# Causal attention before an MLP: the value products of a head pair in one group instead of two

**Profiler page.** One profiled execution on the slowest core, in us unless ns is written; L12 is line 12 of the kernel. 1 busy time (PEld: TensorE's weight loads), 2 busy tenths in 40 slices (PEclk: granted clock), 3 DMA queues, 4 the chain that ended last, 5 costly groups with the idle time before them and its releaser, 6 DMA issues.

```text
span 733.7 us, 12743 instructions
## 1 busy us (share of the span) xinstructions
PE 728.5 (99%) x4790; PEld 666.1 (91%) x4790; DVE 349.4 (48%) x782; ACT 289.9 (40%) x639; POOL 219.1 (30%) x192
## 2 busy tenths in 40 slices
PE   9999999999999999999999999999999999999998
PEld 8878888888899999999999999999988888888886
DVE  5647777777762403212212123024666566565653
ACT  5348778877872312212212122123322222222321
POOL 4847999999930990000000000000000000000000
PEclk9999999999999999999999999999999999999999
DMA  9799887787530364000000000005000000000001
GB/s 258 220 216 283 195 208 194 194 209 178 128 98 1 115 229 173 0 1 0 0 0 0 0 0 0 0 1 205 24 15 21 22 29 14 29 14 29 14 29 44
DMA packets 27787, 62.21 MB, mean 85 GB/s; under 512 B 5360, under 2 KB 13552, under 8 KB 27248
## 3 DMA queue, kind: packets, MB, share of 16 engines
q1 hardware_dynamic: 27760, 61.86, 30.0%
HBM read 45.38 MB, written 11.75 MB: 78 GB/s over the span
## 4 chain that ended last, share of the span: by engine, by line
PE 99%; ACT 0%; DVE 0%; issue 0%; POOL 0%; POOLq 0%
PE ps L698 27%; PE ps L761 14%; PE ps L816 13%; PE ps L790 13%; PE ps L623 6%; PE ps L655 5%; PE ps L548 5%; PE ps L597 3%; PE ps L598 3%; PE ps L799 2%; PE ps L668 1%; PE ps L606 1%; PE ps L605 1%; PE ps L676 1%; PE ps L532 1%; PE ps L544 0%
## 5 line engine op out<-in xcount | busy, mean ns | idle before, releaser
L522 POOL TENSOR_TENSOR st<-st,mhalf 128x1 f32<-128x1 f32 x18 | 9.9, 551 | 433.1 <-DVE st L1206 433.1
L698 PE MATMUL ps<-x_hi,wa_hi 128*128 128x384 f32 x384 | 128.7, 335 | 0.2 <-issue 0.2
L698 PE MATMUL ps<-x_hi,wa_lo 128*128 128x384 f32 x384 | 128.3, 334 | 0.0
L698 PE MATMUL ps<-x_lo,wa_hi 128*128 128x384 f32 x384 | 128.3, 334 | 0.0
L1128 DVE TENSOR_TENSOR ab<-a_sb,ps 128x384 f32<-128x384 f32 x48 | 26.6, 555 | 187.8 <-ACT a_sb L907 187.8
L874 ACT ACTIVATE prob<-prob,nmax 128x128 f32<-128x128 f32 (+2 forms) x144 | 83.0, 578 | 12.6 <-DVE nmax L1093 12.6
L907 ACT ACTIVATE a_sb<-ps 128x384 f32<-128x384 f32 x48 | 23.6, 492 | 124.9 <-PE ps L698 124.9
L698 PEld LDWEIGHTS ps<-x_hi,wa_hi 128*128 128x128 f32 x384 | 72.1, 188 | 0.5 <-issue 0.4
L698 PEld LDWEIGHTS ps<-x_lo,wa_hi 128*128 128x128 f32 x384 | 72.1, 188 | 0.0
L698 PEld LDWEIGHTS ps<-x_hi,wa_lo 128*128 128x128 f32 x384 | 72.1, 188 | 0.0
L761 PE MATMUL ps<-ab_hi,wo_lo 128*128 128x384 f32 x192 | 64.2, 334 | 0.0
(11 more groups left out here) (132 smaller groups left out, 1465.0 us busy)
## 6 DMA issues: line engine op xcount, KB each, us to landing
qraw<-qT SPq DMA_DIRECT2D x32, 288.0 KB, 4.4
kraw<-kT SPq DMA_DIRECT2D x32, 288.0 KB, 4.5
kb<-kst SPq DMA_DIRECT2D x16, 288.0 KB
out<-osb SPq DMA_DIRECT2D x18, 256.0 KB, 2.0
vv<-v_main SPq DMA_DIRECT2D x16, 256.0 KB, 4.5
raw<-w SPq DMA_DIRECT2D x8, 512.0 KB, 6.9
gw_dram<-gw_split SPq DMA_DIRECT2D x4, 1024.0 KB, 4.8
w_two<-w3T SPq DMA_DIRECT2D x5, 512.0 KB, 4.3
```

Source lines behind the costliest of these rows:

```text
L698: mm = e.matmul(o, x[:, f, ws], y[:, k, :], start=(k == 0 and t == 0), stop=(k == KT - 1 and t == 2))
```

**Timings so far.**

| what | value |
|---|---|
| time, median of 3 runs | 736.46 us (736.42 to 740.5) |
| time of the profiled execution | 735.37 us |
| span of the profiled execution | 733.7 us |
| PE, busy | 728.5 us (99%) |
| DVE, busy | 349.4 us (48%) |
| ACT, busy | 289.9 us (40%) |
| POOL, busy | 219.1 us (30%) |
| granted TensorE clock, mean | 1.00 of full speed |
| turning, L623, x384 | 60.2 us busy, 279 ns each |
| value products, L655, share of the chain that ended last | 5% |

**Task.**

```python
# attention: q, k, v (4, 8, 576, 64), s (4, 8, 576)
scores = (q @ k.T) / sqrt(64)
cum = cumsum(maximum(s, 0))
bias = -(cum[:, None] - cum[None, :])
scores = where(causal, -1e9, scores + minimum(bias, 0))
attn = exp(scores - max(scores))
attn = attn / (sum(attn) + 1e-9)
x = (attn @ v) -> (2304, 512)
# MLP 1:  x = ((x @ w1) * (x @ w2)) @ w3 @ w_out
# MLP 2:  h = x @ w_in;  solu = h * softmax(h);  out = (layernorm(solu) * g) @ w_out2
```

**Change tried.**

- All value products of units 0 to 5 of a pair are one group, in slot 1 of the next pair, behind the scores of unit 5 and the turning of unit 1; the tail's products follow directly.
- The turned probabilities of units 0 and 1 get a second buffer, since they are written in slots 0 and 1 before the last pair's are read.
- The tail's products go to bank 7 (that of the spread) instead of bank 5. So the turning of unit 1 waits for the copy of the last turned tail instead of the division of the tail, the tail's products wait for the copy of the spread, and the spread waits for the last division of the tail.
- VectorE divides the last pair (main, then tail) in slot 2 ahead of the row maximum of unit 6, instead of the tail in slot 0 and the main part in slot 1.
- ScalarE copies the turned unit 2 in slot 2 instead of slot 1.

```diff
-EARLY_UNITS, LATE_UNITS = (0, 1, 2, 3), (4, 5)
-EARLY_AT = 4
+TWICE = 2
+MAIN_UNITS = tuple(range(NU - 1))
+
+
+def pt_at(u, par):
+    return PTOFF[u] + (PTW if par and u < TWICE else 0)
...
-TOB, TOC = 5, 2 * P
+TOB, TOC = 7, 0
...
-            pT = sb(ph, "pT", [P, PTW])
+            pT = sb(ph, "pT", [P, PTW + PTOFF[TWICE]])
...
                 elif u == 1:
-                    since(e, x_ready, p)
+                    since(e, pT_ready[NU], p)
...
-            def values(p, i, par, units):
-
-                for u in units:
+            def values(p, i, par):
+
+                for u in MAIN_UNITS:
                     e.wait_ge(pT_ready[u], p + 1)
-                if units[0] == 0:
-                    since(e, xmain_ready, p)
-                    e.wait_ge(v_loaded[par], 32 * (i + 1))
+                since(e, xmain_ready, p)
+                e.wait_ge(v_loaded[par], 32 * (i + 1))
...
-                for u in units:
-                    block = PTOFF[u]
+                for u in MAIN_UNITS:
+                    block = pt_at(u, par)
...
-                if units[-1] == NU - 2:
-                    mm.then_inc(pv_main, 1)
+                mm.then_inc(pv_main, 1)
...
             def values_tail(p, par):
...
                 e.wait_ge(pT_ready[NU], p + 1)
+                e.wait_ge(rmain_ready, p + 1)
...
             def spread_rinv(p):
 
                 e.wait_ge(rwide_ready, p + 1)
+                since(e, x_ready, p)
...
                     if before and u == 1:
                         next_scores(u)
                         transposes(p, u)
+                        values(p - 1, i - 1 + par, 1 - par)
+                        values_tail(p - 1, 1 - par)
                     else:
...
                         next_scores(u)
-                        if before and u == 0:
-                            values(p - 1, i, 1 - par, LATE_UNITS)
-                            values_tail(p - 1, 1 - par)
...
-                    if u == EARLY_AT:
-                        values(p, i, par, EARLY_UNITS)
...
-            values(PAIRS - 1, PAIRS // 2 - 1, 1, LATE_UNITS)
+            values(PAIRS - 1, PAIRS // 2 - 1, 1)
             values_tail(PAIRS - 1, 1)
...
-                    if u in ACT_COPIES and u != 2:
-                        copy_pT(p, u)
-                    if u == 1:
-                        copy_pT(p, 2)
+                    if u in ACT_COPIES:
+                        copy_pT(p, par, u)
...
+                    if u == 2 and before:
+                        divide_main(p - 1)
+                        divide_tail(p - 1)
                     if u < 3:
                         row_max(p, 4 + u)
...
-                    if u == 0 and before:
-                        divide_tail(p - 1)
...
-                    if u == 1 and before:
-                        divide_main(p - 1)
```

More of the change, by code:

```diff
@@ L892, in copy_rinv, with copy_pT @@
                 e.activation(rmain[:, :], ps[:, RB, :], ACT.Copy).then_inc(rmain_ready, 1)
-            def copy_pT(p, u):
+            def copy_pT(p, par, u):
                 e.wait_ge(trans_done[u], p + 1)
-                w = P * BLOCKS[u]
-                e.activation(pT[:, PTOFF[u]:PTOFF[u] + w], ps[:, TB + u % 2, 0:w], ACT.Copy)\
+                w, at = P * BLOCKS[u], pt_at(u, par)
+                e.activation(pT[:, at:at + w], ps[:, TB + u % 2, 0:w], ACT.Copy)\
                     .then_inc(pT_ready[u], 1)
@@ L914, in pair @@
                         widen_rinv(p)
-                    if u in ACT_COPIES and u != 2:
-                        copy_pT(p, u)
-                    if u == 1:
-                        copy_pT(p, 2)
+                    if u in ACT_COPIES:
+                        copy_pT(p, par, u)
                     if u == NU - 2:
-                        copy_pT(p, NU - 1)
+                        copy_pT(p, par, NU - 1)
                     if u == NU - 1 and not more:
@@ L1101, in copy_pT @@
                     return
-                w = P * BLOCKS[u]
-                e.tensor_copy(pT[:, PTOFF[u]:PTOFF[u] + w], ps[:, TB + u % 2, 0:w])\
+                w, at = P * BLOCKS[u], pt_at(u, p % 2)
+                e.tensor_copy(pT[:, at:at + w], ps[:, TB + u % 2, 0:w])\
                     .then_inc(pT_ready[u], 1)
```

**Effect.** The kernel now needs 1.9% more time.

The changed kernel takes 751.3 us (median of 4 runs, 750.69 to 751.58) against 736.44 us before (median of 4, 735.34 to 740.5). The ratio is 1.019, with a 95% interval of 1.0161 to 1.0219: slower, by 14.9 us. The span of the profiled execution went from 733.7 to 749.0 us, with a granted TensorE clock of 1.00 in both. Nearly all of it (15.2 of 15.3 us) lies in attention: from the first scores to the first product of the MLP it was 49.14 to 213.17 us before, 164.0 us, and is 49.56 to 228.78 us now, 179.2 us.

What follows compares the result with a forecast made beforehand. The prediction took TensorE to bound the attention phase; waits of 0.8 and 0.5 us less 0.2 us gained made 1.1, taken as about 1.0 us a pair, 15 us in 15 pairs: 751 us, 741 to 757 in 8 of 10 cases.

Steps and rivals of the forecast that it cites:

- The anchor: ScalarE from the exponential of unit 6 on: works without a pause, tied to the scores of unit 6, and doesn't move.
- The first wait: TensorE at the turning of unit 6: there at 152.1, waits about 0.8 us for ScalarE's copy of unit 4, ending 152.88.
- The second wait: TensorE at the spread: there at 153.9, but the widened reciprocals are ready only at 154.4, another 0.5 us.
- The long slot gives nothing back: Slot 1, now some 4 us long, leaves ScalarE idle and gives nothing back.
- The gain: Joining two groups of values, and unit 1's turning no longer waiting for the tail's division: 0.2 us saved a pair.
- The sum: Per pair 0.8 + 0.5 - 0.2 = 1.1 us, about 1.0 us if copies land early; pairs 0 to 14 pay: 15 us.
- The strongest other side: ScalarE's copy and widening come sooner, no wait appears, only 0.2 us a pair is left: 733 us; within 1% 0.13.

**Why the prediction was right.**

The main cause first: the kernel became slower because the early value products were the work that TensorE did while ScalarE copied. Without them in slot 4, TensorE comes to the turning of unit 6 (the tails of the query rows) while ScalarE hasn't yet copied the turned unit 4 out of the same PSUM bank, and to the spread of the reciprocals before they are widened. Those two waits stand in 15 pairs and are 11.3 and 4.0 us by the profile, 15.3 us together; the time grew by 14.9 us, from 736.44 to 751.3 us. With the early products put back into slot 4 and all else of the change kept, both waits are gone and the time is 733.8 us. With the products left in one group and only ScalarE's copies and the widening taken earlier, it is 737.0 us. The cause is shown from both sides.

- **The anchor.** The prediction said that ScalarE's chain from the exponential of unit 6 is tied to the scores of unit 6 and doesn't move. It held to the hundredth: 1.79 us to the copy of unit 4 and 3.25 us to the widening, before and after.
- **The first wait**, ahead of the turning of unit 6, was put at 0.8 us, from the end of the copy of unit 4 and the time at which TensorE would come without the early products. Read from start to start of the matmuls it is 0.94 us (the profile's idle column has 0.77 us). The estimate took off the group's busy time, 1.53 us, where its step from start to start is 1.47 us; but the steps into and behind the group went with it (0.24 to 0.13 us and 0.41 to 0.35 us), so TensorE came about 0.1 us sooner than estimated, and it started 0.06 us after the end of the copy.
- **The second wait**, of the spread for the widened reciprocals, was put at 0.5 us and is 0.43 us by the starts.
- **The long slot gives nothing back.** The prediction said that ScalarE only stands idle in slot 1, which the joined products make long. It held: ScalarE stood idle for 1.56 us of a pair in it, waiting for TensorE to turn unit 2. It can't use that time, since the next instruction in its order needs what TensorE makes behind the long group.
- **The gain** was mis-sized: joining the two groups of products and dropping the wait of unit 1's turning for the division of the tail were put at 0.2 us a pair, and all gains together are about 0.45 us. That is an estimate: the losses are the two waits, 0.94 and 0.43 us, and 0.17 us by which the two groups behind them took longer, 1.54 us, while the pair grew by 1.09 us. With the early products back in slot 4 and the rest of the change kept, a pair takes 10.34 us against 10.50, so 0.16 us of the gain have nothing to do with joining them. By the starts, only some 0.06 us of it is the turning of unit 1, which came 0.29 us after a score matmul of 512 columns where the changed kernel has 0.23 us; the rest of it wasn't taken apart. The joining gives the other 0.29 us: 0.17 us in the products, 2.23 us as one group of 40 (166.46 to 168.69 us) where they had taken 1.47 and 0.93 us as two, and about 0.12 us in the change from other work to the products in slot 4. The rows of the kernel before:

```profile
150.95 0.28 PE L597 MATMUL ps<-kst,qhi 128*128 128x256 f32 x1
151.07 0.28 PE L598 MATMUL ps<-kb,qlo 74*128 74x256 f32 x1
...
152.78 0.66 PE L623 MATMUL ps<-ident,prob 128*128 128x128 f32 x4
153.19 0.42 PE L597 MATMUL ps<-kst,qhi 128*128 128x384 f32 x1
...
155.88 1.09 PE L655 MATMUL ps<-pT,vv 128*64 128x128 f32 x16
156.81 0.75 PE L668 MATMUL ps<-pT,vv 128*64 128x64 f32 x20
```

The group of 24 started at 151.31 us, 0.24 us after a score matmul of 256 columns whose follower otherwise comes after 0.12 us, so going over to the products of 64 columns cost about 0.12 us there. The Trainium skill, "TensorEngine Tiling (Array Packing)", says under "Key Properties" that a change of the tiling mode drains TensorE; that step agrees with it, though the trace doesn't name the mode.
- **The sum.** Taken exactly, two terms were too small on opposite sides: losses of 1.54 us instead of 1.3, gains of 0.45 instead of 0.2. They came out at 1.09 us a pair where the prediction's sum had 1.1; that the two errors cancelled is luck, while the mechanism is not. The prediction then went down to 1.0 us in case the copies land early. They didn't; over the attention phase it is still 15.2 us in 15 pairs, 1.0 us each, because the pairs aren't all like the one read (in the first, the turning of unit 6 lost only 0.55 us).
- **The strongest other side**, no wait at all and 733 us, needed ScalarE's results sooner than the trace had them. Nothing in the change made them sooner. When they were made so, by moving three instructions of ScalarE, the time was 737 us and not lower. By the starts, the turning of unit 6 then still lost 0.18 us to ScalarE's copy of unit 4, and the turning of the tail's last block 0.30 us to VectorE's copy of unit 5.

The Trainium skill, "Perfetto Trace Analysis", speaks in its section "Optimizing Scalar/DVE Operations" of the case that ScalarE and VectorE cause bubbles on other engines without being saturated. The trace agrees: ScalarE is busy 39% of the span here and holds TensorE up 15.3 us. The same page says in "Optimization Strategy" that a gap that keeps coming back can mean too few buffers for the next tile. The trace agrees so far as the first wait is for one of two PSUM banks; but here most of the wait went (751.3 to 737.0 us) by another order of ScalarE and the same number of banks. So the order is enough to remove it; no run had more banks.

**What to carry to other kernels.**

Where the bounding engine has no gap, ask of each group of its work which other engine's result comes ready while it runs; a group that seems to be in the wrong place may be what hides a copy. The test takes two rows: the end of the copy, and the start of its reader less the time of the group that is to be moved. If the group must go, move the helper's instructions that the bounding engine needs first ahead of those that it needs later, and look for all waits of the chain at once: taking away most of the first wait alone, by moving the copy of unit 4 ahead, left the time at 751.1 us.

**What was not expected of the hardware.**

The value products (128 columns of turned probabilities against 64 columns of values) took less time each as one group: 40 instructions in 2.23 us from start to start, 56 ns each, against 61 ns each in the group of 24 (1.47 us) and 58 ns in that of 16 (0.93 us). That doesn't show faster products, but a fixed part of each group: the groups of 16 and 40, both followed by the tail's products, differ by 24 instructions and 1.30 us, 54 ns each, and the group of 24 was followed by a turning. And a wait of up to 0.3 us of TensorE can lack its bracket in the timeline: in the changed kernel with three of ScalarE's instructions moved earlier, the turning of the tail's last block started 0.47 us after a matmul that otherwise has its follower after 0.17 us, and the row names no wait. Steps from start to start show such losses, the idle column doesn't.
